# A fused attention and two-MLP kernel: the second MLP's two layers issued in turns of three products

**Profile.** One profiled execution on the slowest core, in us unless ns is written; L12 is line 12 of the kernel. 1 busy time (PEld: TensorE's weight loads), 2 busy tenths in 40 slices (PEclk: granted clock), 3 DMA queues, 4 the chain that ended last, 5 costly groups with the idle time before them and its releaser, 6 DMA issues.

```text
span 604.4 us, 10731 instructions
## 1 busy us (share of the span) xinstructions
PE 597.3 (99%) x3969; PEld 560.0 (93%) x3969; DVE 428.9 (71%) x977; ACT 299.4 (50%) x742; POOL 197.0 (33%) x221
## 2 busy tenths in 40 slices
PE   8999999999999999999999999999999999999997
PEld 7799999999999999999999989989899898998996
DVE  3857668667756575554555898878878798787875
ACT  3955554433214322222343776566655766566564
POOL 5575577000000000001323583434434344343441
PEclk9999999999999999999999999999999999999999
DMA  8999877323221220012444100001000100001001
GB/s 202 210 221 211 214 122 131 58 43 66 47 35 36 42 52 0 1 36 72 140 139 134 40 1 2 1 1 53 1 2 1 53 2 0 1 0 54 2 0 52
DMA packets 96563, 37.43 MB, mean 62 GB/s; under 512 B 70960, under 2 KB 89920, under 8 KB 96320
## 3 DMA queue, kind: packets, MB, share of 16 engines
q1 hardware_dynamic: 96512, 36.76, 26.0%
HBM read 32.71 MB, written 3.15 MB: 59 GB/s over the span
## 4 chain that ended last, share of the span: by engine, by line
PE 85%; SPq 13%; issue 1%; DMA 0%; DVE 0%; ACT 0%
PE acc L1029 14%; PE acc L1031 14%; PE acc L1030 14%; PE hid L1029 10%; PE hid L1031 10%; PE hid L1030 10%; SPq L293 4%; PE att L1031 4%; PE att L1029 4%; PE att L1030 4%; SPq L401 2%; PE hid L1019 1%; SPq L366 1%; PE att L990 1%; PE att L997 1%
## 5 line engine op out<-in xcount | busy, mean ns | idle before, releaser
L1029 PE MATMUL hid<-x_hi,w_in_hi 128*128 128x384 f32 x384 | 129.8, 338 | 0.9 <-DVE g_lo L867 0.9
L1031 PE MATMUL hid<-x_hi,w_in_lo 128*128 128x384 f32 x384 | 129.6, 337 | 0.0
L1030 PE MATMUL hid<-x_lo,w_in_hi 128*128 128x384 f32 x384 | 128.9, 336 | 0.0
L562 POOL TENSOR_TENSOR w_out_lo<-w_out_raw,w_out_hi 128x512 fp32r<-128x512 f32 x32 | 41.3, 1292 | 211.6 <-ACT w_out_hi L593 211.1
L593 ACT ACTIVATE g_hi<-hid 128x384 fp32r<-128x384 f32 x96 | 48.2, 503 | 101.4 <-PE acc L1031 89.6
L583 POOL TENSOR_SCALAR qpart<-habs,ab 128x384 f32<-128x384 f32 x64 | 43.8, 684 | 141.6 <-ACT poly L747 141.0
L1029 PE MATMUL acc<-g_hi,w_out_hi 128*128 128x384 f32 x256 | 88.3, 345 | 0.0
L1030 PE MATMUL acc<-g_lo,w_out_hi 128*128 128x384 f32 x256 | 86.3, 337 | 0.0
L1031 PE MATMUL acc<-g_hi,w_out_lo 128*128 128x384 f32 x256 | 86.2, 337 | 0.0
L1031 PE MATMUL acc<-w_out_hi,g_lo 128*128 128x512 f32 x192 | 76.1, 396 | 0.0
L1030 PE MATMUL acc<-w_out_lo,g_hi 128*128 128x512 f32 x192 | 75.6, 394 | 0.0
(11 more groups left out here) (164 smaller groups left out, 1124.7 us busy)
## 6 DMA issues: line engine op xcount, KB each, us to landing
w_in_raw<-in_moe_w_in_dram SPq DMA_DIRECT2D x32, 256.0 KB, 4.3
w_out_raw<-in_moe_w_out_dram SPq DMA_DIRECT2D x16, 512.0 KB, 4.5
vw<-in_v_dram SPq DMA_DIRECT2D x32, 120.0 KB, 4.6
out_dram<-out_sb SPq DMA_DIRECT2D x12, 256.0 KB, 2.0
k_blk<-in_k_dram SPq DMA_DIRECT2D x46, 52.0 KB, 2.6
q_blk<-in_q_dram SPq DMA_DIRECT2D x48, 48.0 KB, 2.1
vs_raw<-in_v_dram SPq DMA_DIRECT2D x2, 768.0 KB, 7.9
k_raw<-in_k_dram SPq DMA_DIRECT2D x4, 208.0 KB
```

The source lines that it names most:

```text
L562: pool.tensor_tensor(w_out_lo[:, f, :], w_out_raw[:, f, :], w_out_hi[f][:, :].bitcast(F32), ALU.subtract).then_inc(pool_w_out, 1)
L1029: pe.matmul(dst, lhs[0], rhs[0], start=start, stop=False)
L1030: pe.matmul(dst, lhs[0], rhs[1], start=False, stop=False)
L1031: return pe.matmul(dst, lhs[1], rhs[0], start=False, stop=stop)
```

**Timings so far.**

| what | value |
|---|---|
| median of three runs | 609.93 us (606.58 to 610.86) |
| the profiled execution, its own time | 606.12 us |
| its span in the profile | 604.4 us |
| PE (TensorE matmul) busy | 597.3 us, 99% |
| PEld (TensorE weight load) busy | 560.0 us, 93% |
| DVE (VectorE) busy | 428.9 us, 71% |
| ACT (ScalarE) busy | 299.4 us, 50% |
| POOL (GpSimd) busy | 197.0 us, 33% |
| granted TensorE clock | full in all 40 slices |

**Task.**

```python
def _moe_ref(x, w_in, w_out, alpha):
    h = x @ w_in
    g = np.maximum(h, 0.0) + alpha * np.minimum(h, 0.0)
    return (g @ w_out).astype(np.float32)

def _moe2_ref(x, w_in, w_out, a, b):
    h = x @ w_in
    h2 = h * h
    h3 = h2 * h
    P = a[0] + a[1] * h + a[2] * h2 + a[3] * h3
    Q = 1.0 + np.abs(b[0]) * np.abs(h) + np.abs(b[1]) * h2
    g = P / (Q + 1e-06)
    return (g @ w_out).astype(np.float32)
```

**Patch.** In the steps 4 to 61 of the second MLP the first layer's four products and the second layer's three are issued in turn (one, one, one, ...), beginning and ending with the first layer, in place of all four and then all three. The waits stay with the first part of each; the wait for an accumulator stays with its tile. The other steps are as before.

```diff
@@ -1076,30 +1076,33 @@
                     elif f == FT - 1:
                         mm.then_inc(pe_x2, 1)
 
-            def hidden2(i):
+            def hidden2(i, pairs=range(KD)):
                 n, f = i // FT, i % FT
-                if f == 0:
+                if f == 0 and pairs[0] == 0:
                     if n < 2:
                         pe.wait_ge(dve_x2, KD * (n + 1))
                     else:
                         pe.wait_ge(dve_x3, KD * (n - 1))
-                if n == 0:
+                if n == 0 and pairs[0] == 0:
                     pe.wait_ge(dve_w_in, f + 1)
-                if i < 2:
+                if pairs[0]:
+                    pass
+                elif i < 2:
                     pe.wait_ge(dve_x, JOBS)
                 elif i < 4:
                     pe.wait_ge(dve_g, STEPS - 4 + i + 1)
                 else:
                     pe.wait_ge(dve_g2, i - 3)
-                hidden(hid2[i % 4], f, n % 2, pe_h2)
-
-            def output2(i):
+                hidden(hid2[i % 4], f, n % 2, pe_h2, pairs)
+
+            def output2(i, tiles=range(TT)):
 
                 n, f = i // FT, i % FT
-                pe.wait_ge(dve_g2, i + 1)
-                if n == 0:
-                    pe.wait_ge(pool_w_out, FT + f + 1)
-                for t in range(TT):
+                if tiles[0] == 0:
+                    pe.wait_ge(dve_g2, i + 1)
+                    if n == 0:
+                        pe.wait_ge(pool_w_out, FT + f + 1)
+                for t in tiles:
                     o = n * TT + t
                     if f == 0 and n == 0:
                         pe.wait_ge(dve_x2, 2 * KD)
@@ -1145,6 +1148,12 @@
                 hidden2(i)
                 output1(STEPS - LAG1 + i, (0, 1, 2, 3))
             for i in range(LAG1, STEPS + LAG2):
+                if LAG2 <= i < STEPS - 2:
+                    for kk in range(KD):
+                        hidden2(i, [kk])
+                        if kk < TT:
+                            output2(i - LAG2, [kk])
+                    continue
                 if i < STEPS - 1:
                     hidden2(i)
                 if i == STEPS - 2:
```

**Effect.** Run time went up by 0.94%.

The changed kernel takes 611.98 us (median of 20 runs, 610.21 to 615.79) against 606.15 us for the kernel before (20 runs, 604.86 to 610.86; the three early runs are among them). The ratio is 1.0094, with a 95% interval of 1.0074 to 1.0113: slower by 5.7 us on 606.15, a little under 1%; the medians are 5.8 us apart. The runs of each kernel fall into two groups about 4 us apart, 14 and 6 runs before the change (medians 605.90 and 609.89 us) and 11 and 9 runs after it (610.99 and 614.77 us), so that the change costs 5.1 us between the lower groups and 4.9 us between the upper ones, and a median or a ratio also moves with the share of runs in the upper group. The profiled execution took 610.87 us, and its span is 609.1 us against 604.4 us.

A forecast was written before the change was run, and what follows sets the result against it. TensorE, without idle time in the second MLP, sets the pace at 4.20 us a step. Border waits of 4.7 us plus 0.9 us at the tail add 5.6 us to 609.9: 615.5 us, 8 times in 10 between 611.5 and 619.

The forecast's parts named there:

- TensorE waits for accumulator copies at three chunk borders: Second MLP, first-layer group ends later: TensorE stands still 1.45 us, with restarting 1.6, at each of three borders, 4.7 us.
- one wait at the tail: Step 63's first layer needs g_lo of step 59, which had 1.23 us to spare; forecast 0.9 us of wait.
- the slack: Outside borders and tail, g_lo was still to come 1.2 us before its buffer is needed, so no wait.
- Taking turns: Second MLP: alternating products by threes should cost TensorE nothing by itself, as no product is added or removed.
- The way to the other side: Not slower, about 610 us, if 384-column matmuls ran in about 0.167 us instead of 0.175, giving back 5.6 us.
- The restart: At each chunk border, restarting TensorE raises its standstill from 1.45 to 1.6 us.

**Why the prediction was right.**

Forecast were 615.5 us and 0.9% slower, from a base of 609.9 us; measured were 611.98 us and 0.94% slower. The absolute time was 3.5 us high because of the base: two of the three early runs of the kernel before were near 610 us, against 6 of all twenty, whose median is 606.15 us. So the measured time lies only 0.5 us above the lower end of the range. The difference, 5.6 us forecast, was 5.7 us by the ratio, 5.8 us by the medians and 5.36 us in the traces, from the first matmul of step 4 to the last of all; that it agrees to 0.1 us is luck, that it agrees to some tenths is not.

- **Main cause: TensorE waits for accumulator copies at three chunk borders.** The forecast said that the turns move the end of the first layer's group 2.1 us later, to the step's end, that ScalarE reaches the two copies 2.6 us after that end, and that TensorE wants the accumulator 1.75 us after it. Forecast 1.6 us per border, 4.7 in all; measured 1.62 and 4.9 us, most of the 5.36 us. With TensorE's order untouched and only ScalarE's two copies moved ahead of its wait for the group, the kernel took 606.54 us, 0.998 of the kernel before (0.9951 to 1.0009), and no such wait was left in the trace. With three steps at each border put back to the old order, all four products and then the three, it took 606.29 us.
- **The second cause: one wait at the tail.** Step 63's first product follows step 62's without output work between them; it needs the bank of step 59, which VectorE's g_lo releases, and had 1.23 us to spare. The 2.1 us of delay took that and more. Forecast 0.9 us, measured 1.03 us. With the steps 60 and 61 put back to the old order as well as those at the borders the kernel took 605.33 us, 0.96 us less than with those at the borders alone, and TensorE had no wait left from 400 us on.
- **Elsewhere the slack held.** The forecast left 1.2 us between g_lo and the need for its bank in ordinary steps, and no ordinary step shows a wait in the trace.
- **Taking turns is not what costs.** The forecast held that a change of bank and width every three matmuls is free. With the second layer first and then the first layer, with no turns at all but the same late end of the group, the kernel took 617.53 us, ratio 1.015 (1.0114 to 1.0185): in its trace 7.9 us were lost at the borders by waiting and 3.1 us more by a lower clock behind two of the waits. The late end is what hurts. With turns kept in all 58 steps and only the two copies moved, the border cost was gone.
- **The way to the other side was real but small.** The forecast named a gain in TensorE's rate as what could cancel the loss, if 384-column matmuls went from 0.175 to 0.167 us. A step in turns takes 4.187 us in place of 4.200 us, 0.8 us over 58 steps. From 360 to 575 us of the two traces the start behind a 384-column matmul comes after 174.8 ns on average in turns and 175.8 ns before, and behind a 512-column matmul after 232.2 ns in both, so the gain is in the narrow ones, about 1 ns each where 8 ns were needed. Why they are that much quicker is not shown.
- **Terms not in the sum:** the last step's output takes 0.15 us longer than before, and the turns give back the 0.8 us. With them the terms measured add up to 5.28 us, against the 5.6 us forecast.

**What to carry to other kernels.**

Reordering an engine that has no idle time gained only 0.8 us here, but it moves the moments at which it releases and wants buffers; list for every wait how long after the moved event its partner is ready, and how long after it the buffer is wanted. The waits that lost here occur once per chunk, where ScalarE has extra work at the end of its own step, and at the tail, where two steps of the first layer follow each other. At the borders the remedy was in the consumer's order: two copies moved into ScalarE's idle time took the whole border cost away. Compare kernels by a stretch of the trace that begins with the changed code, since here the part ahead of it varied by 1.5 us from profile to profile.

**What the runs showed of the hardware.**

A pause of TensorE can cost more than its length. In the kernel with the second layer first, each border left TensorE without a matmul from one start to the next for 2.77 us, 2.37 us of it idle in the profile. After two of the three pauses, 1 to 1.5 us after the matmuls had begun again at their usual pace, the granted clock fell from 1.00 to 0.50, the lower of its two levels (1.2 against 2.4 GHz), 384-column matmuls then came every 0.32 us in place of 0.175, and 1.55 to 1.57 us were lost each time; after the third, equal pause it stayed full. The pauses in turns, 1.66 us from start to start with 1.31 us idle, did not do this in the profile of the changed kernel: the granted clock was 1.00 around all three and around the tail's. Whether they did in other executions cannot be told, since the mean granted clock was 0.994 to 0.997 in 8 of 20 runs of the changed kernel and also in 9 of 23 of the kernel before, which has no such pause. The Trainium skill, page "TensorE: Matmul & The Clock Gate", section "HAM oscillation — how this bites in real kernels", says that waits between bursts of matmuls can bring the clock down to half, so that the next burst starts slow; by that page, the two dips would be this effect. The trace agrees with 0.50 granted behind the pause, but not in two points: in the page's example the waits are about 3 to 5 us long, where 2.77 us sufficed here, and the first matmuls behind the pause still came at their usual pace. The stretches ahead of all three pauses look alike, with TensorE busy and a granted clock of 1.00, so what decides between a dip and none is not shown here.

The restart itself is short. The first of the pair of copies starts at 409.81 us, and a copy takes 0.588 us (median of the twelve in the kernel before), so it ends near 410.40; the waiting matmul starts at 410.45, and the one behind it comes 0.11 us later than usual. Together 0.16 us on top of the copy itself, against the 0.15 that the forecast had put in.
